# First-chunk schedule of a fused attention, MLP and gated-convolution kernel: loads split by need, all scores first, later weight splits

## The diff under test

The inputs of a group are packed as q with k, and v by itself, instead of q with v, and k. In the first chunk the loads are issued in the order in which they are needed, the scores of all four groups stand before the first transpose, and each group has a probability buffer of its own. The orders of chunk 0 on TensorE, ScalarE and VectorE are written anew. Of the weight pieces that GpSimd splits, all but the first wait until chunk 0's scaled activations are done, and VectorE makes the low part of the first; the pieces are taken in the order in which the products need them. Five identity matmuls stand before the first scores. Left out below are the signature and the names of new semaphores.

```diff
@@ -45,7 +45,7 @@
 SUM_EPS = 1e-9
 
 
-WARM = 30
+WARM_LOADS, WARM = 5, 30
 
 SCORE_AT = {2 * g + 2: g for g in range(GP)}
 TURN_AT = {f + 1: g for f, g in SCORE_AT.items()}
...
@@ -93,8 +93,8 @@
 
     rest_at = used[0]
     SLOTS = 2
-    qv_sb = place("qv_sb", [SLOTS, 2 * 4 * G2])
-    k_sb = place("k_sb", [SLOTS, 4 * G2])
+    qk_sb = place("qk_sb", [SLOTS, 2 * 4 * G2])
+    v_sb = place("v_sb", [SLOTS, 4 * G2])
     prob_at = used[0]
     prob = place("prob", [4 * G2])
     probT_at = used[0]
@@ -111,12 +111,12 @@
 
     used[0] = max(used[0], rest_at + 4 * (2 * KC * F2 + KC * S))
     late_at = used[0]
-    qv_first = at("qv_first", [GP - SLOTS, 2 * 4 * G2], F32, late_at)
-    k_first = at("k_first", [GP - SLOTS, 4 * G2], F32, late_at + (GP - SLOTS) * 4 * 2 * 4 * G2)
-    prob_first = at("prob_first", [4 * G2], F32, late_at + (GP - SLOTS) * 4 * 3 * 4 * G2)
+    qk_first = at("qk_first", [GP - SLOTS, 2 * 4 * G2], F32, late_at)
+    v_first = at("v_first", [GP - SLOTS, 4 * G2], F32, late_at + (GP - SLOTS) * 4 * 2 * 4 * G2)
     xnh, xnl = place("xnh", [KC, NT], F32R), place("xnl", [KC, NT], F32R)
     RING = 3
     hh, hl = place("hh", [RING, NT], F32R), place("hl", [RING, NT], F32R)
+    prob_first = at("prob_first", [GP - 1, 4 * G2], F32, used[0])
     x_cur = place("x_cur", [KC, NT])
     assert used[0] <= nc.sbuf_usable_end
 
@@ -170,15 +170,19 @@
         return ps[:, n, :]
 
     def prob_at_group(c, gl_):
-        return prob_first if isinstance(c, int) and c == 0 and gl_ % 2 else prob
-
-    def group_at(c, gl_):
+        return prob_first[:, gl_ - 1, :] if isinstance(c, int) and c == 0 and gl_ else prob[:, :]
+
+    def slot(of, of_first, c, gl_):
 
         if isinstance(c, int) and c == 0 and gl_ >= SLOTS:
-            return qv_first[:, gl_ - SLOTS, :], k_first[:, gl_ - SLOTS, :], first_in[gl_ - SLOTS], 32
-        n = gl_ // SLOTS * 32
-        return qv_sb[:, gl_ % SLOTS, :], k_sb[:, gl_ % SLOTS, :], qkv_in[gl_ % SLOTS], (
-            n + 32 if isinstance(c, int) and c == 0 else c * (32 * GP // SLOTS) + n)
+            return of_first[:, gl_ - SLOTS, :]
+        return of[:, gl_ % SLOTS, :]
+
+    def landed(sems, sems_first, c, gl_):
+
+        if isinstance(c, int) and c == 0:
+            return (sems_first[gl_ - SLOTS] if gl_ >= SLOTS else sems[gl_]), 16
+        return sems[gl_ % SLOTS], c * (16 * GP // SLOTS) + gl_ // SLOTS * 16
 
     ps_mean = ps[:, SCO, 0:NT]
 
...
@@ -263,12 +269,18 @@
         if W_IN <= p < W_OUT:
             pool.wait_ge(wh_pool, p - W_IN + 1)
         else:
-            pool.wait_ge(wh_act, p + 1 if p < W_IN else p + 1 - (W_OUT - W_IN))
+            pool.wait_ge(wh_act, SPLIT_ORDER.index(p) + 1 if p < W_IN else p + 1 - (W_OUT - W_IN))
         _, raw, hi, lo = piece(p)
         nc.gpsimd.tensor_tensor(lo, raw, hi.bitcast(F32), ALU.subtract).then_inc(wl_done, 1)
 
+    SPLIT_ORDER = [0, *(p for f in range(FT - 1) for p in (2 * f + 2, 2 * f + 1)), 2 * FT - 1, *range(W_IN, W_END)]
+
     def weights_ready(eng, p):
-        eng.wait_ge(wl_done, p + 1)
+
+        if p == 0:
+            eng.wait_ge(wl0_done, 1)
+        else:
+            eng.wait_ge(wl_done, SPLIT_ORDER.index(p))
 
     def before(b, f, n):
 
@@ -280,14 +292,15 @@
 
         @block.sync
         def _(sp):
-            def load_group(c, gl_):
-
-                g = c * GP + gl_
-                if not (isinstance(c, int) and c == 0):
-                    sp.wait_ge(value_done, g - SLOTS + 1)
-                qv_to, k_to, landed, _ = group_at(c, gl_)
-                sp.dma_start(qv_to, qv[g]).then_inc(landed, 16)
-                sp.dma_start(k_to, kk[g]).then_inc(landed, 16)
+            def load_qk(c, gl_):
+
+                sem_of, _ = landed(qk_in, qk0_in, c, gl_)
+                sp.dma_start(slot(qk_sb, qk_first, c, gl_), qk[c * GP + gl_]).then_inc(sem_of, 16)
+
+            def load_v(c, gl_):
+
+                sem_of, _ = landed(v_in, v0_in, c, gl_)
+                sp.dma_start(slot(v_sb, v_first, c, gl_), vv[c * GP + gl_]).then_inc(sem_of, 16)
 
             w2_tiles = w2.rearrange("(f p) n -> p f n", p=P)
 
@@ -301,8 +314,14 @@
                 tiles = slice(n * PER_LOAD, (n + 1) * PER_LOAD)
                 sp.dma_start(w2_raw[:, tiles, :], w2_tiles[:, tiles, :]).then_inc(weights_in[2 * n + 1], 16)
 
-            for gl_ in range(GP):
-                load_group(0, gl_)
+            load_qk(0, 0)
+            load_qk(0, 1)
+            load_v(0, 0)
+            load_qk(0, 2)
+            load_v(0, 1)
+            load_qk(0, 3)
+            load_v(0, 2)
+            load_v(0, 3)
             load_w1(0)
             load_w2(0)
             sp.dma_start(g_sb[:, :], g_ln).then_inc(small_in, 16)
@@ -315,7 +334,9 @@
                 sp.sem_inc(o_stored[s], 16)
             with sp.Fori(1, NC) as c:
                 for gl_ in range(GP):
-                    load_group(c, gl_)
+                    sp.wait_ge(value_done, c * GP + gl_ - SLOTS + 1)
+                    load_qk(c, gl_)
+                    load_v(c, gl_)
 
 
             sp.wait_ge(xnl_done, NC * KC)
@@ -358,7 +379,8 @@
                                     pattern=[[-1, P]], channel_multiplier=1).then_inc(const_ready, 1)
             pool.wait_ge(ones_raw, 1)
             nc.gpsimd.tensor_copy(ones[:, :], xc[:, 0, 0:P]).then_inc(const_ready, 1)
-            for p in range(W_IN):
+            pool.wait_ge(xn0_done, GP)
+            for p in SPLIT_ORDER[1:W_IN]:
                 split_lo(pool, p)
             for p in range(W_IN, W_OUT):
                 split_hi(pool, nc.gpsimd.tensor_copy, p)
@@ -381,6 +403,11 @@
                 nc.tensor.matmul(o, wh, xl, start=False, stop=False)
                 return nc.tensor.matmul(o, wl, xh, start=False, stop=last)
 
+            def warm(n):
+
+                for _ in range(n):
+                    nc.tensor.matmul(ps[:, ATT, 0:P], ident[:, :], ident[:, :], start=True, stop=True)
+
             def by_quarters():
 
 
@@ -388,16 +415,16 @@
 
             def scores(c, gl_):
 
-                qv_of, k_of, landed, count = group_at(c, gl_)
-                pe.wait_ge(landed, count)
+                of = slot(qk_sb, qk_first, c, gl_)
+                pe.wait_ge(*landed(qk_in, qk0_in, c, gl_))
 
                 if not isinstance(c, int):
                     pe.wait_ge(sub_done, c * GP + gl_)
                 by_quarters()
                 for p in range(8):
-                    cols = slice(p * QC, (p + 1) * QC)
+                    cols, k_cols = slice(p * QC, (p + 1) * QC), slice((8 + p) * QC, (9 + p) * QC)
                     for h in (slice(0, 64), slice(64, 128)):
-                        mm = nc.tensor.matmul(ps_score(c, gl_)[h, cols], qv_of[h, cols], k_of[h, cols],
+                        mm = nc.tensor.matmul(ps_score(c, gl_)[h, cols], of[h, cols], of[h, k_cols],
                                               start=True, stop=True)
                 mm.then_inc(score_done, 1)
 
@@ -418,14 +445,15 @@
                 pe.wait_ge(probT_done, c * GP + gl_ + 1)
                 if isinstance(c, int):
                     need(pe, x_done, gl_ - 1)
-                qv_of = group_at(c, gl_)[0]
+                pe.wait_ge(*landed(v_in, v0_in, c, gl_))
+                v_of = slot(v_sb, v_first, c, gl_)
                 by_quarters()
                 for p in range(8):
                     g, i = divmod(p, KC)
                     to = slice(i * G2 + g * QC, i * G2 + (g + 1) * QC)
                     for u in (slice(0, 64), slice(64, 128)):
                         mm = nc.tensor.matmul(ps_val(c, gl_)[u, to],
-                                              qv_of[u, (8 + p) * QC:(9 + p) * QC],
+                                              v_of[u, p * QC:(p + 1) * QC],
                                               probT[u, p * QC:(p + 1) * QC], start=True, stop=True)
                 mm.then_inc(value_done, 1)
 
@@ -497,29 +525,29 @@
                 down(j, FT - 1)
 
             pe.wait_ge(const_ready, 3)
+            warm(WARM_LOADS)
             scores(0, 0)
             scores(0, 1)
+            scores(0, 2)
+            scores(0, 3)
             turn(0, 0)
-            scores(0, 2)
             values(0, 0)
             turn(0, 1)
-            scores(0, 3)
+            turn(0, 2)
+            values(0, 1)
             first_mean(0)
-            values(0, 1)
-            turn(0, 2)
             first_mean(1)
+            turn(0, 3)
             first_var(0)
             values(0, 2)
-            turn(0, 3)
             first_var(1)
+            values(0, 3)
             first_mean(2)
-            values(0, 3)
+            first_mean(3)
             first_var(2)
-            first_mean(3)
             first_var(3)
 
-            for _ in range(WARM):
-                nc.tensor.matmul(ps[:, ATT, 0:P], ident[:, :], ident[:, :], start=True, stop=True)
+            warm(WARM)
             pe.wait_ge(xnl_done, GP)
             with pe.Fori(0, NC - 1) as j:
                 chunk(j, True)
```

(72 more changed lines are left out.)

## The computation

```python
# 1: attention inside chunks of 64 positions, per head
scores = scale * q_c @ k_c.T                  # (B, H, 9, 64, 64)
attn = exp(scores - max(scores)); attn = attn / (sum(attn) + 1e-9)
x = (attn @ v_c), heads side by side          # (B, S, 512)
# 2: layer norm and MLP with a residual
mu, var = mean(x), mean((x - mu) ** 2)
xn = (x - mu) / sqrt(var + 1e-6) * g_ln
x = x + relu(xn @ w_ch1) @ w_ch2              # 512 -> 2048 -> 512
# 3: projection, convolution of 3 taps along the sequence, gate, projection
h = relu(x @ w_in)                            # 512 -> 1024
conv = sum_k conv_w[k] * shift(h, k - 1)
out = (h * sigmoid(conv)) @ w_out             # 1024 -> 512
```

## Baseline

| | |
|---|---|
| median of 3 runs | 1335.9 us (1335.64 to 1336.87) |
| profiled execution | 1336.29 us, span 1334.5 us |
| busy share of the span | PE 98%, DVE 51%, ACT 29%, POOL 5% |
| chain that ended last | PE 98%, DVE 1% |
| first pass of VectorE (row maximum of group 0) | starts at 6.80 us |
| first feed-forward matmul | starts at 48.81 us |
| small passes of VectorE in a softmax (L797, L799) | 0.17 us and 0.20 us |
| first split of a weight on GpSimd | starts at 31.91 us, 1.42 us |
| granted TensorE clock | 1.00, but 0.66 from 35 to 40 us |

### Profiler output for the unedited kernel

One profiled execution on the slowest core, in us unless ns is written; L12 is line 12 of the kernel. 1 busy time (PEld: TensorE's weight loads), 2 busy tenths in 40 slices (PEclk: granted clock), 3 DMA queues, 4 the chain that ended last, 5 costly groups with the idle time before them and its releaser, 6 DMA issues.

```text
span 1334.5 us, 20623 instructions
## 1 busy us (share of the span) xinstructions
PE 1313.9 (98%) x8460; PEld 1122.4 (84%) x8460; DVE 674.9 (51%) x1012; ACT 387.4 (29%) x621; POOL 68.6 (5%) x73
## 2 busy tenths in 40 slices
PE   5899999999999999999999999999999999999999
PEld 5788888888888888888888888888989989989997
DVE  4555543553543543544544544312966666666661
ACT  3534212212212212212212312212833333333330
POOL 0434000000000000000000000123000000000000
PEclk9999999999999999999999999999999999999999
DMA  9020020020020110110110100311101101101001
GB/s 367 29 72 25 31 71 24 31 71 24 31 71 24 36 66 24 47 55 24 55 47 24 55 24 0 131 64 51 53 16 61 67 16 59 67 16 59 31 17 56
DMA packets 29102, 69.65 MB, mean 52 GB/s; under 512 B 2448, under 2 KB 2448, under 8 KB 28560
## 3 DMA queue, kind: packets, MB, share of 16 engines
q1 hardware_dynamic: 24320, 59.79, 12.6%
q10 hardware_dynamic: 4752, 9.44, 1.8%
HBM read 50.35 MB, written 18.87 MB: 52 GB/s over the span
## 4 chain that ended last, share of the span: by engine, by line
PE 98%; DVE 1%; DMA 0%; ACT 0%; issue 0%; SPq 0%
PE ps L380 30%; PE ps L382 30%; PE ps L381 30%; PE ps L427 3%; PE ps L400 3%; PE ps L412 1%; PE ps L522 1%; DMA k_sb<-in_kk 0%; PE ps L450 0%; PE ps L442 0%; PE ps L436 0%; PE ps L435 0%; DVE row_max L785 0%; ACT square L665 0%; ACT x_next L660 0%; DVE prob_first L788 0%
## 5 line engine op out<-in xcount | busy, mean ns | idle before, releaser
L849 DVE SCALAR_TENSOR_TENSOR hl<-ps,hh 128x512 fp32r<-128x512 f32 x144 | 99.6, 692 | 350.8 <-ACT hh L606 350.8
L380 PE MATMUL ps<-xnh,w1h 128*128 128x512 f32 x576 | 228.6, 397 | 0.2 <-issue 0.2
L380 PE MATMUL ps<-hh,w2h 128*128 128x512 f32 x576 | 227.3, 395 | 0.0
L382 PE MATMUL ps<-xnh,w1l 128*128 128x512 f32 x576 | 224.7, 390 | 0.0
L381 PE MATMUL ps<-xnl,w1h 128*128 128x512 f32 x576 | 224.5, 390 | 0.0
L382 PE MATMUL ps<-hh,w2l 128*128 128x512 f32 x576 | 224.5, 390 | 0.0
L381 PE MATMUL ps<-hl,w2h 128*128 128x512 f32 x576 | 224.1, 389 | 0.0
L606 ACT ACTIVATE hh<-ps 128x512 fp32r<-128x512 f32 x144 | 86.0, 598 | 436.5 <-PE ps L382 434.4
L380 PEld LDWEIGHTS ps<-xnh,w1h 128*128 128x128 f32 x576 | 108.1, 188 | 24.3 <-DVE xnl L903 0.4
L382 PEld LDWEIGHTS ps<-hh,w2l 128*128 128x128 f32 x576 | 108.1, 188 | 23.0
L382 PEld LDWEIGHTS ps<-xnh,w1l 128*128 128x128 f32 x576 | 108.1, 188 | 22.8
(11 more groups left out here) (104 smaller groups left out, 1839.6 us busy)
## 6 DMA issues: line engine op xcount, KB each, us to landing
qv_sb<-in_qv SPq DMA_DIRECT2D x34, 512.0 KB, 3.4
x_scratch<-x_cur ACTq DMA_DIRECT2D x9, 1024.0 KB, 4.3
y_raw<-x_scratch SPq DMA_DIRECT2D x8, 1152.0 KB, 5.8
out<-o_sb SPq DMA_DIRECT2D x36, 256.0 KB, 2.0
k_sb<-in_kk SPq DMA_DIRECT2D x34, 256.0 KB, 3.5
w_raw<-in_w SPq DMA_DIRECT2D x8, 1024.0 KB, 14.0
wi_raw<-in_w_in SPq DMA_DIRECT2D x1, 2048.0 KB, 7.5
wo_raw<-in_w_out SPq DMA_DIRECT2D x1, 2048.0 KB, 8.4
```

The lines of the kernel that those rows point to most:

```text
L380: nc.tensor.matmul(o, wh, xh, start=first, stop=False)
L382: return nc.tensor.matmul(o, wl, xh, start=False, stop=last)
L849: nc.vector.scalar_tensor_tensor(hl[:, f % RING, :], ps_hid(f), 0.0, hh[:, f % RING, :].bitcast(F32), ALU.max, ALU.subtract).then_inc(hl_d ...
```

## A guess before measuring

TensorE was taken to set the end (98% of the chain of waits). Softmax ending at 20.7 us, a 17 us tail and warming matmuls to near 39 us put the first product at 39 to 41 us: 1327.3 us, range 1325.0 to 1330.8.

## Timing with the edit

Run time went down by 0.88%.

The changed kernel takes 1324.7 us (median of 4 runs, 1324.3 to 1324.75); the kernel before took 1336.4 us beside it (1335.64 to 1337.09). The ratio is 0.9912, 95% interval 0.9895 to 0.9929: 11.7 us off. The predicted time was 1327.3 us with a range down to 1325.0 us, so direction and place were right and the measured time lies 0.3 us under the range.

A forecast was written before the change was run, and what follows sets the result against it.

The forecast's parts named there:

- That all of it passes to the end: First chunk, up to the first feed-forward matmul at 48.81 us: a microsecond saved there is one off TensorE's end.
- the withheld weight splits would stall nothing later: GpSimd's weight splits, 1.3 us each, wanted at two per 5.5 us, four halves ready at the start: no later stall.
- the sizes in the sum: First chunk: softmax to 20.7 us, operands ready near 38 us, warming matmuls to near 39 us; 8 to 10 us saved.
- an allowance behind them: After the warming matmuls' end near 39 us, the first real matmul was put at 39 to 41 us.
- That VectorE would run nearly unbroken: Chunk 0 softmax: about 6.3 + 13 plus 1.4 us of waits, ending at 20.7 us, 7 us earlier.
- the shared probability buffers: Old kernel's softmax: after scores 1 at 10.84 us, VectorE waited on these buffers; last normalisation ended at 27.7 us.
- That GpSimd's splits slow the scalings: VectorE's scalings, 1.14 us undisturbed, 3.56 us beside splits; holding splits back gives about 2.4 us in the last, 1 first.
- That the warming matmuls become the last wait: TensorE before the first product: 30 matmuls follow the last variance near 32 us, take 6.86 us, end near 39 us.
- The path to the last split: VectorE's tail from last normalisation to last split: 20.8 us before, estimated at 17 us, operands ready near 38 us.
- The slow clock as the way to no gain: TensorE, starved between early scores and means, stays slow through warming (13.7 us); ends at 1337 us; no separate chance given.

## Looking back

### Why the gain was there, and why it was larger than predicted

**Main cause.** The first chunk cannot hide behind anything, and VectorE's softmax is its longest chain. In the old order the scores of group 2 stood behind the transposes of group 0, which need its normalised probabilities, and those of group 3 behind the next transposes. VectorE therefore waited for scores for 14.4 us, of which 6.8 us before its first pass and 7.6 us in three stalls. With all scores first, and with q and k loaded ahead of v, it waits for them 5.8 us, once. The last normalisation ends 8.7 us earlier (27.7 to 19.0 us) and the first feed-forward matmul 12.35 us earlier (48.81 to 36.46 us); the timed median fell by 11.7 us, from 1336.4 to 1324.7 us. Moving the scores alone in the old kernel took 4.9 us off the start of the first product (1331.4 us); moving them back alone in the new one put 5.6 us on (1330.4 us). That is the largest single part, two fifths of the gain or a little more from either side. The rest is in smaller parts, by the start of the first product: loads in order of need, 1.6 us (with the loads group by group the kernel took 1326.45 us); weight splits held back, about 1.3 us (without the wait, 1326.35 us); the early identity matmuls, 0.9 us, or 0.4 us by the timed medians (without them, 1325.1 us). Taken back singly these four make some 8 to 9 us of 12.35. The parts act on each other, so this is no exact sum. The 3 to 4 us that are left lie in part between the last normalisation and the first product, a stretch that fell from 21.1 to 17.5 us, of which the splits held back explain 1.3 us. By the rows, a variance and a mean that took 1.83 and 1.91 us there, at a granted clock of 0.66 from 35 to 40 us, where such a one takes 1.16 us at 1.00, account for up to 1.4 us more. No run took the new orders behind the softmax, the packing of q with k or the separate buffers alone, so their shares are not shown.

**That all of it passes to the end.** The prediction reasoned that with TensorE at 98% of the chain, a microsecond in the first chunk is one off the end. It was right. In each of the seven other kernels that were measured, the span moved against the kernel before with the first feed-forward matmul, to within 0.4 us: 12.35 us against 12.0 us for the change, 4.89 us against 4.9 us for the scores alone. It also held that the withheld weight splits would stall nothing later, and TensorE waits for nothing behind the first product.

**The step that failed: the sizes in the sum.** The prediction added up the softmax, the stretch behind it and the warming matmuls to the start of the first product. The mechanism was right, but the gain forecast at the first product, 8 to 10 us, was too small beside 12.35 us. Against the middle of the forecast (40 us) the first product came 3.5 us early: 1.7 us from the softmax, 0.5 us from the stretch between its end and the last variance, 0.2 us from the warming matmuls and 1.1 us from an allowance behind them.

**That VectorE would run nearly unbroken.** Right in kind, and 1.7 us too dear. The prediction set the last normalisation at 20.7 us: a start at 6.3 us, 13 us of passes, 1.4 us of waits. Measured were a start at 5.77 us, 12.5 us of passes and one wait of 0.7 us, for an exponential: 19.0 us. The passes were too dear by rounding up: four of 0.69 us, one of 0.17 and one of 0.20 us are 3.13 us a group and 12.5 us for four groups, which is what was measured; the prediction wrote 3.2 and then 13. The wait for the second scores was zero: those of two groups took 2.46 us together, where each had taken 1.97 us. The prediction gave no price to the five early matmuls that bring part of this; without them VectorE waited 0.29 us there, and began at 6.26 us.

**Why VectorE had stood still before.** The prediction put the stalls behind the second row maximum down to the shared probability buffers. That was wrong, without harm to its sum: those stalls, 3.12 and 1.84 us, were waits for the scores of groups 2 and 3, queued behind the transposes, and no subtraction waited for a buffer. With the scores alone moved forward in the old kernel, the buffers cost 0.65 us.

**That GpSimd's splits slow the scalings.** Confirmed. It was read from 1.14 us against 3.56 us, and all four scalings take 1.14 us now. With the splits let go again, they take 2.79 and 2.15 us and the first product waits for the activations. A reciprocal that lay beside a GpSimd pass from start to end in the kernel before took 0.95 us, as without one. The scaling reads two tensors in SBUF, the reciprocal one; the trace agrees with the Trainium skill, GPSIMD Engine Reference, section 1, Specifications, which says that GpSimd shares its SBUF interfaces with VectorE and that they contend when a VectorE instruction has two SBUF inputs. The sizes, 2.4 us on the last one and 1 us on the first, were read well, but part is paid elsewhere: GpSimd now starts beside the last two activation splits, which take 2.36 instead of 1.45 us. By the run without the wait, 1.3 us of it reach the first product.

**That the warming matmuls become the last wait.** Right: the last split ends at 35.7 us, TensorE comes out of the 30 matmuls at about 36.5 us, and the first product follows without a gap. The last variance was put near 32 us, and the 30 matmuls behind it started at 29.84 us; 1.7 us of this are the softmax passed on, and the stretch from the last normalisation to there, put at 11.3 us, took 10.8. The 30 matmuls, put at 6.9 us, took 6.6 us from their start to the first product. From their forecast end near 39 us the prediction went on to 39 to 41 us without naming what would take the time; nothing did. The path to the last split did not decide: from the last normalisation it was put at 17 us and took 16.7. All these errors have one sign, and together they carried the time just past the low end of the range (10.9 us of gain). That it came so near the range says little for the single terms.

**The slow clock as the way to no gain.** The prediction's strongest rival had TensorE starved between scores and means, at the slow clock through the warming matmuls (13.7 us). That did not come about in the changed kernel: the 30 matmuls take 6.86 us and the granted clock reads 1.00 (2.4 GHz) in every stretch; by their durations only the early matmuls, up to 4.2 us, and part of the first scores ran slower. The mechanism is real though. With the scores put back behind the transposes, TensorE idled 3.66 us, the granted clock was 0.50 (1.2 GHz) from 11 to 17 us, and the kernel took 1330.4 us. With the same order and identity matmuls in the gaps it took 1327.3 us, at clock 1.00. So issuing the scores first acts twice: of the 5.3 us that it takes off the softmax, some 3.2 us come from the order itself and some 2.1 us from the clock that stays up. In the kernel before, TensorE ran at half speed by its durations up to 18.8 us (32 score matmuls 1.97 us, the first transposes 1.12 us), so the 4.9 us that moving the scores gave there may be of both kinds too; no run separates them in that kernel. The Trainium skill, TensorE: Matmul & The Clock Gate, section HAM oscillation — how this bites in real kernels, describes this pattern, idle gaps between bursts after which the array runs at half clock; the run with the scores put back agrees, with the granted clock at 0.50 behind its gap of 3.66 us.

### What to carry to other kernels

Where a first stage has nothing to hide behind, list the longest chain's waits and move ahead of everything the producers that need only a load: here two moved lines were worth some 5 us, because a producer had been queued behind its own consumer's result. An in-order engine's gap should be priced with its clock too; work that is ready early fills the gap, and where there is none, useless matmuls did. When adding up passes, keep the digits of the rows and let no allowance into the sum without a wait that it stands for: here the rows gave 12.5 us and were right, and the rounding to 13 us and the unnamed allowance behind the last wait made nearly half of the miss.

### What the hardware did that was not expected

- The clock fell without a long idle gap. With the first chunk's loads issued group by group, the longest gaps between the scores were 1.50 and 0.79 us, and the granted clock was 0.91 from 5 to 10 us and 0.75 from 10 to 15 us; the 64 score matmuls of the last two groups took 3.53 us, against 1.15 us for 32 just before.
- The granted clock reads 1.00 in the first 17 us of the kernel before although 32 score matmuls take 1.97 us there, as they do where it reads 0.50 in the kernel with the scores put back. Before the first change on record the durations tell the speed, and the clock column does not.
- The moment at which TensorE becomes fast at the start is not the same in each kernel's profiled run, though the instructions ahead of it are: the scores of groups 0 and 1, back to back, took 2.46, 2.80, 3.26 and 3.55 us in four kernels with the same five matmuls before them (the changed one, the scores put back, the splits not held back, the gaps filled). Their first row maxima start between 5.77 and 6.28 us, so half a microsecond of a difference seen in one profile of each can be this.
